# A delta-rule attention with two feed-forward blocks: loads reordered, the last group routed in parts, token marks loaded with the rows

### What does this kernel compute?

```python
batch, n_heads, seq, head_dim = (4, 8, 768, 48)       # attention
for t in range(S):
    kt, vt, bt = (k_n[:, :, t], v[:, :, t], beta[:, :, t, None])
    y[:, :, t] = np.einsum('bhd,bhde->bhe', q[:, :, t], state)
    v_old = np.einsum('bhde,bhd->bhe', state, kt)
    state = state + bt[:, :, :, None] * np.einsum('bhd,bhe->bhde', kt, vt - v_old)
# 3072 tokens of 384: dense block (d_ff 2048)
h = x @ w_in
g = np.maximum(0.01 * h, h)
x = g @ w_out
# experts: E = 8, F = 1024
logits = x @ w_gate
e_idx = np.argmax(logits, axis=1)
gate_w = probs[np.arange(N), e_idx]
eom = 1.0 / (1.0 + np.exp(-(x @ w_output_gate)))
for e in range(E):
    mask = e_idx == e
    h = np.maximum(x[mask] @ w1[e], 0.0)
    out[mask] = gate_w[mask, None] * eom[mask, e, None] * (h @ w2[e])
```

### What does the change do?

- Weights: all loads of dense weights move to the sync engine's queue and are cut in pieces, two under way at a time; `w_out_t` first, then after the keys of group 1 `w_in`, then after the first output transfers `w_out`. The values of group 1 come after them.
- Prologue: the diagonal scores of group 1 no longer stand inside the first solve but behind the first outputs. The key scores and the state update of group 1 move from before the first dense piece to between such pieces.
- Queries: `load_qt(g + 2)` is issued ahead of both `move_y` of group g+1. The first half of the first `move_y` is issued by two engines.
- Last group: gated, ranked and scattered in two parts, three batches and then one. The plan of tiles has 11 steps in place of 15, the pads are scattered after three of them, and each engine reads the counts of expert 0 ahead.
- Marks: weight and token number come with the rows (386 columns in place of 384) and are copied aside; the `cid` transfer is gone. ScalarE in place of VectorE copies the rows out of PSUM.

```diff
+PARTS = [(g, 0, B) for g in range(NG - 1)] + [(NG - 1, 0, B - 1), (NG - 1, B - 1, B)]
-PLAN = 7 + NE
+PLAN = 11
+FIRST_MOVES = 5
...
     if g == 0:
+        mlp(3.9)
+        for s in range(4):
+            out.append(("k", 1, s))
+            if s % 2:
+                mlp(2.6)
+        out.append(("state", 0, 0))
         for s in range(4):
             if s % 2 == 0:
-                mlp(5.2)
+                mlp(2.6)
             out.append(("q", 1, s))
...
+    if g == NG - 1:
+        last = PIECES - NF1
+        out.extend(("mlp", g, i) for i in range(n, last + 2))
+        out.append(("gate", g, 0))
+        out.extend(("mlp", g, i) for i in range(last + 2, last + 7))
+        out.append(("rank", g, 0))
+        n = last + 7
...
+            def load_halves(dst, src, loaded):
+
+                for i in range(2 * KD):
+                    k, f = i // 2, slice(i % 2 * F1 // 2, (i % 2 + 1) * F1 // 2)
+                    if i >= 2:
+                        wait(loaded[i % 2], 16 * (i // 2))
+                    sp.dma_start(dst[:, k, f], src[k * P:(k + 1) * P, f]).then_inc(loaded[i % 2], 16)
...
             load_qt(0)
+            sp.dma_start(wroute[:, :, :], w_route.rearrange("(k p) n -> p k n", p=P)).then_inc(route_loaded, 16)
+            load_halves(woutT, w_out_t, woutT_loaded)
             load_rows(v_sb[0], v_rows, 0, v_loaded[0])
...
-            load_rows(k_sb, k_rows, 0, k_loaded)
-            load_rows(v_sb[1], v_rows, 1, v_loaded[1])
             wait(q_mm, 4)
             load_kt(1)
+            load_halves(win, w_in, win_loaded)
             load_qt(1)
-            move_y(0, 0)
-            move_y(0, 1)
+            load_rows(k_sb, k_rows, 0, k_loaded)
+            move_y(sp, 0, 0, XT_PARTS[:FIRST_MOVES])
+            move_y(sp, 0, 1, XT_PARTS)
+            for i in range(4):
+                f = slice(i * NF1 // 4, (i + 1) * NF1 // 4)
+                if i >= 2:
+                    wait(wout_loaded[i % 2], 16 * (i // 2))
+                sp.dma_start(wout[:, f, 0:DM], w_out.rearrange("(f p) n -> p f n", p=P)[:, f, :]).then_inc(wout_loaded[i % 2], 16)
+            load_rows(v_sb[1], v_rows, 1, v_loaded[1])
...
-                move_y(g + 1, 0)
-                move_y(g + 1, 1)
                 if g + 2 < NG:
+                    wait(out_mm, 2 * (g + 1) + 1)
                     load_qt(g + 2)
+                for half in range(2):
+                    move_y(sp, g + 1, half, XT_PARTS)
...
-                    sp.wait_ge(transposed, i + 1)
-                    sp.dma_start(xrow, slots[bass.ds(j * P + e * REGION, P), 0:DM]).then_inc(tile_loaded, 16)
+                    sp.wait_ge(mark_copied, i + 1)
+                    sp.dma_start(xrow, slots[bass.ds(j * P + e * REGION, P), :]).then_inc(tile_loaded, 16)
...
-                    pool.dma_start(cid[:, :], slots[bass.ds(j * P + e * REGION, P), DM:ROW]).then_inc(cid_loaded, 16)
-                    pool.wait_ge(cid_loaded, i * 16 + 16)
                     pool.wait_ge(y_ready, i + 1)
...
-                    dve.wait_ge(cid_loaded, i * 16 + 16)
+                    dve.wait_ge(mark_copied, i + 2)
+                    dve.wait_ge(y_free, i + 1)
+                    dve.tensor_copy(token[:, :], mark[:, 1:2])
+                    dve.tensor_copy(weight[:, :], mark[:, 0:1]).then_inc(mark_taken, 1)
...
             for s in range(STAGES):
                 solve(0, s)
-                if s == 2:
-                    diag_scores(1)
             outputs(0)
-            for s in range(4):
-                k_scores(1, s)
-            new_state(0)
+            diag_scores(1)
```

More of the change, by code:

```diff
@@ L53 @@
 GATED = 7
-GATE = GATED + B + 8
+PARTS = [(g, 0, B) for g in range(NG - 1)] + [(NG - 1, 0, B - 1), (NG - 1, B - 1, B)]
+GATE = 12
+ASSIGN = [hi - lo + 3 for _, lo, hi in PARTS]
+ROUTED = [sum(GATE + n for n in ASSIGN[:i]) for i in range(len(PARTS) + 1)]
 NORM = 9
-PLAN = 7 + NE
+PLAN = 11
 XT_PARTS = [(h, lo, hi) for h in range(H) for lo, hi in
@@ L164, in build @@
         h2 = tiles[:, 0:NF2 * P].rearrange("p (m t) -> p m t", m=NF2)
-        xrow = tiles[:, 1024:1024 + DM]
+        xrow = tiles[:, 1024:1024 + ROW]
         xt2 = tiles[:, 1536:1536 + DM].rearrange("p (k t) -> p k t", k=KD)
         y_sb = tiles[:, 2048:2048 + DM]
-        cid = sb("cid", [P, 2])
+        mark = sb("mark", [P, 2])
+        weight = sb("weight", [P, 1])
+        token = sb("token", [P, 1], I32)
         late_sizes = dict(ht=NF1 * PAIR_T, xt1=KD * B * P, rows=B * ROW)
@@ L217, in build @@
         ntile = sb("ntile", [P, NE])
+        ntile2 = sb("ntile2", [P, NE])
         ends_i = sb("ends_i", [P, NE], I32)
@@ L274, in invert, with move_y, rank_bank @@
                 done += 2
+        def move_y(eng, g, half, parts):
+            eng.wait_ge(y_copied, 2 * g + half + 1)
+            eng.sem_inc(passed if g or half or parts[0] == XT_PARTS[0] else act_passed, 1)
+            for h, lo, hi in parts:
+                p0 = (h // PAIRS) * HI + lo - h * D
+                src = yt[p0:p0 + hi - lo, :, :].rearrange("p (b r) t -> p b r t", b=B)
+                dst = xt[g % 2][lo % P:lo % P + hi - lo, lo // P, :].rearrange("p (b t) -> p b t", b=B)
+                eng.dma_start(dst[:, 2 * half:2 * half + 2, :],
+                              src[:, 2 * half:2 * half + 2, h % PAIRS, :]).then_inc(xt_loaded[half], 16)
+        def rank_bank(i):
+            return x2p[:, 1, :] if i < NG - 1 else hp[:, 0, :]
         def experts_tiles(eng, e):
@@ L357, in _ @@
                 sp.dma_start(w2_sb[e], w2[e].rearrange("(m p) n -> p m n", p=P)).then_inc(w_loaded[e], 16)
+            sp.wait_ge(plan_step, PLAN)
+            first_tiles = experts_tiles(sp, 0)
             sp.wait_ge(rows_scattered, 16 * B * NG)
@@ L363, in _ @@
                     sp.wait_ge(pads_scattered[e], 16 if e == 0 else 16 * (NE - 1))
-                count, end = experts_tiles(sp, e)
+                count, end = first_tiles if e == 0 else experts_tiles(sp, e)
                 with sp.Fori(0, count) as j:
                     i = j + begin
-                    sp.wait_ge(transposed, i + 1)
-                    sp.dma_start(xrow, slots[bass.ds(j * P + e * REGION, P), 0:DM]).then_inc(tile_loaded, 16)
+                    sp.wait_ge(mark_copied, i + 1)
+                    sp.dma_start(xrow, slots[bass.ds(j * P + e * REGION, P), :]).then_inc(tile_loaded, 16)
                 begin = end
-            sp.wait_ge(transposed, begin + 1)
-            sp.dma_start(xrow, slots[(NE - 1) * REGION:(NE - 1) * REGION + P, 0:DM]).then_inc(tile_loaded, 16)
+            sp.wait_ge(mark_copied, begin + 1)
+            sp.dma_start(xrow, slots[(NE - 1) * REGION:(NE - 1) * REGION + P, :]).then_inc(tile_loaded, 16)
             sp.wait_ge(tile_loaded, begin * 16 + 16)
@@ L405, in scale_v, with scatter_rows @@
                 pool.tensor_tensor(vv, vv, nrm_rows[:, :].unsqueeze(2).broadcast_to([P, U, D]), ALU.mult).then_inc(v_scaled, 1)
-            def scatter_rows(g):
-                pool.wait_ge(gate_step, GATE * (g + 1))
+            def scatter_rows(i):
+                g, lo, hi = PARTS[i]
+                pool.wait_ge(gate_step, ROUTED[i + 1])
+                pool.wait_ge(x2_copied, B * g + hi)
                 pool.sem_inc(pool_passed, 1)
-                for s in range(B):
+                for s in range(lo, hi):
                     pool.indirect_dma_start(slots[:, :], bass.IndirectOffsetOnAxis(slot_i[:, s:s + 1].bitcast(U32), 0),
@@ L431, in _ @@
                 scatter_rows(g)
-            pool.wait_ge(plan_step, PLAN)
+            scatter_rows(NG)
+            pool.wait_ge(plan_step, 3)
             for e in range(NE):
@@ L436, in _ @@
                                         padrows[:, :], None).then_inc(pads_scattered[min(e, 1)], 16)
+            pool.wait_ge(plan_step, PLAN)
+            first_tiles = experts_tiles(pool, 0)
+            pool.sem_inc(y_free, 1)
             begin = 0
@@ L440, in _ @@
                     pool.wait_ge(pads_scattered[e], 16 if e == 0 else 16 * (NE - 1))
[L441 removed]
+                count, end = first_tiles if e == 0 else experts_tiles(pool, e)
                 with pool.Fori(0, count) as j:
                     i = j + begin
[L444 to L445 removed]
                     pool.wait_ge(y_ready, i + 1)
                     pool.sem_inc(pool_passed, 1)
[L448 removed]
+                    pool.indirect_dma_start(out, bass.IndirectOffsetOnAxis(token[:, 0:1].bitcast(U32), 0), y_sb, None,
                                             bounds_check=N - 1, oob_is_err=False).then_inc(stored, 16)
                     pool.wait_ge(stored, i * 16 + 16)
[L451 removed]
+                    pool.sem_inc(y_free, 1)
                 begin = end
@@ L476, in solve, with copy_y @@
                                  att[blk, 2 * half + 1, 0:RH * D]).then_inc(w_copied[1], 1)
[L478 to L484, removed]
+            def copy_y(g, half):
+                if g >= 1:
+                    act.wait_ge(xt_loaded[half], XT_DMAS * g)
```

(141 more changed lines are left out.)

57 lines of the change are left out of this document (7 added, 50 removed).

### Where does the old version spend its time?

The page is one execution under the profiler, slowest core; times in us unless marked ns, Lnnn a source line. Parts: engine busy times, 40 slices in busy tenths (PEclk is TensorE's granted clock), DMA queues, the critical chain, the costliest instruction groups (busy, mean ns, idle before and its releaser), DMA issues.

```text
span 1177.1 us, 23832 instructions
## 1 busy us (share of the span) xinstructions
PE 1086.3 (92%) x10349; PEld 851.6 (72%) x10349; DVE 317.4 (27%) x710; ACT 167.3 (14%) x302; POOL 299.8 (25%) x447
## 2 busy tenths in 40 slices
PE   5879999899799998999899999999398999999996
PEld 5868687587586876687686877767186778878874
DVE  4833151262232523152232511311201101111110
ACT  2412022020211120021211111101000000000000
POOL 0308401840570118210580100100312211111111
PEclk7659999898899998999999999999699999999998
DMA  9913010420500214020200019200234331011110
GB/s 238 260 30 82 0 30 21 89 55 3 107 2 1 56 26 85 1 56 3 55 1 1 29 28 380 75 1 1 80 140 147 137 139 38 28 34 40 33 34 17
DMA packets 65864, 75.90 MB, mean 64 GB/s; under 512 B 23807, under 2 KB 54241, under 8 KB 64976
## 3 DMA queue, kind: packets, MB, share of 16 engines
q1 hardware_dynamic: 54704, 41.47, 14.6%
q0 software_dynamic: 7808, 23.66, 5.6%
q10 hardware_dynamic: 3264, 9.46, 2.5%
HBM read 58.54 MB, written 11.83 MB: 60 GB/s over the span
## 4 chain that ended last, share of the span: by engine, by line
PE 76%; SPq 10%; DMA 8%; issue 3%; DVE 1%; POOL 1%; ACT 1%; POOLq 0%; DVEq 0%; ACTq 0%
PE hp L923 22%; PE x2p L939 20%; PE hp L1038 10%; PE x2p L1028 9%; SPq L316 5%; DMA cid<-slots 3%; PE att L881 3%; PE att L872 3%; SPq L301 2%; PE att L815 2%; DMA arena<-in_qt 2%; PE att L892 2%; SPq L289 2%; PE att L847 2%; DMA out<-arena,cid 1%
## 5 line engine op out<-in xcount | busy, mean ns | idle before, releaser
L939 PE MATMUL x2p<-wout,late 128*128 128x400 f32 x768 | 273.4, 510 | 0.0
L939 PEld LDWEIGHTS x2p<-wout,late 128*128 128x128 f32 x768 | 144.9, 193 | 104.5 <-issue 5.2
L1028 PEld LDWEIGHTS x2p<-arena 128*128 128x128 f32 x1344 | 156.0, 194 | 8.4 <-ACT arena L551 1.3
L1028 PE MATMUL x2p<-arena 128*128 128x128 f32 x1344 | 156.3, 277 | 0.9 <-ACT arena L551 0.9
L1038 PE MATMUL hp<-arena 128*128 128x384 f32 x448 | 149.5, 487 | 7.2 <-DVE arena L781 7.2
L923 PE MATMUL hp<-arena,win 128*128 128x256 f32 x576 | 130.8, 383 | 1.6 <-DMA arena<-arena 1.6
L923 PE MATMUL hp<-late,win 128*128 128x256 f32 x576 | 128.6, 381 | 0.0
L1038 PEld LDWEIGHTS hp<-arena 128*128 128x128 f32 x448 | 83.0, 190 | 60.0 <-DVE arena L781 8.1
L493 ACT COPY late<-hp 128x512 f32<-128x512 f32 x96 | 56.2, 585 | 468.5 <-PE hp L923 468.5
L923 PEld LDWEIGHTS hp<-arena,win 128*128 128x128 f32 x576 | 107.7, 190 | 17.5 <-issue 1.7
L923 PEld LDWEIGHTS hp<-late,win 128*128 128x128 f32 x576 | 108.5, 190 | 16.1
(11 more groups left out here) (126 smaller groups left out, 805.2 us busy)
## 6 DMA issues: line engine op xcount, KB each, us to landing
arena<-in_w SPq DMA_DIRECT2D x8, 1536.0 KB, 16.9
arena<-in_w POOLq DMA_DIRECT2D x8, 1536.0 KB, 8.9
arena<-slots SPq DMA_DIRECT2D x29, 192.0 KB, 2.3
arena<-in_qt SPq DMA_DIRECT2D x12, 384.0 KB, 6.4
late<-in_w_out_t ACTq DMA_DIRECT2D x1, 3072.0 KB, 21.5
win<-in_w_in ACTq DMA_DIRECT2D x1, 3072.0 KB, 30.5
wout<-in_w_out ACTq DMA_DIRECT2D x1, 3072.0 KB, 46.6
arena<-in_kt SPq DMA_DIRECT2D x7, 384.0 KB, 4.6
```

The costliest lines, as they stand in the source:

```text
L939: ins = pe.matmul(x2p[:, t, 0:DM + NL], ht[:, f, t * P:(t + 1) * P], wout[:, f, :], start=(f == 0), stop=(f == NF1 - 1))
L1028: ins = pe.matmul(x2p[:, m // 4, (m % 4) * P:(m % 4 + 1) * P], w1_sb[e % NW][:, k, m * P:(m + 1) * P], xt2[:, k, :], start=(k == 0), stop= ...
```

### What were the times without the change?

| what | before |
|---|---|
| time, median of 3 (lowest to highest) | 1180.29 us (1179.96 to 1180.66) |
| the profiled execution: time, span | 1179.11 us, 1177.1 us |
| TensorE busy (PE), share of the span | 1086.3 us, 92% |
| VectorE, ScalarE, GpSimd busy | 317.4, 167.3, 299.8 us |
| granted TensorE clock, mean; in 30 to 60 us; 60 to 90 us; 330 to 630 us | 0.942; 0.62; 0.53; 0.97 |
| DMA share in 0 to 30 us; 30 to 60 us; 60 to 90 us | 1.01; 0.95; 0.14 |
| one set of 32 score matmuls (L815) at full clock | 1.99 us |
| one scatter of rows on GpSimd (L411), mean | 998 ns |
| one transfer of the output layout (L316), issue to issue | about 0.65 us |
| two issues of large expert weights on GpSimd's queue, to landing | 8.9 us (median) |

### What was predicted before the run?

The prediction took TensorE, busy for 92% of the span, to bound the kernel; 22 + 4 + 9 + 7 + 7 = 49 us, of which it kept 47, gave 1133 us, 8 times in 10 between 1119 and 1149 us.

### Did it help?

New time over old: 0.972, so faster.

The changed kernel takes 1146.81 us (median of 4 runs, 1145.26 to 1149.67) against 1180.12 us of the kernel before in the same comparison: ratio 0.972, 95% interval 0.970 to 0.974, so 33 us faster, where 47 us were forecast. The time lies inside the forecast's range of 1119 to 1149 us, near its slow end.

The account below looks back on a forecast made before the run.

Parts of the forecast that it names:

- three places: Steady groups (22 us and 4 for the clock), dense block to experts (about 7 us), expert loop (about 7 us).
- The term for the clock: Steady groups: perhaps 4 us more, as the granted clock dips less around the waits for queries.
- its terms, 15 and 3 less 10: Prologue: outputs end some 15 us sooner, split transfers save 3 us, moved matmuls cost 10 us; net about 9.
- the first solve stand for the keys of group 1: Prologue: the first solve waited for group 1's keys, landed at 59.2 us; diagonal scores waited 9.0 and about 5 us.
- the 18 that the forecast added up: Prologue, up to the first dense piece: outputs some 15 us sooner and 3 us saved by split transfers.
- The moved key scores and state update: Prologue: four sets of key scores of 2 us and the state update, 10 us together, now stand between dense pieces.
- the way to end slower: Prologue: group 1's values, loaded last, delay GpSimd's inversion, and weight pieces delay the first dense piece; about 1190 us.
- the two harms named there: Prologue: TensorE stands at the second solve for the late inversion; the first dense piece comes beyond 150 us.
- The handoff to the experts: Last dense matmul to first transpose, 19 us: three scatters, four short VectorE pairs and reading counts leave; about 7 us.
- The expert loop: Experts: late marks held up VectorE and TensorE waited 7.2 us; with marks in the rows about 7 us go.
- the prologue's term: Prologue: a net gain of about 9 us.
- the other three terms: Queries with their clock (22 and 4 us), handoff to the experts (7 us) and expert loop (7 us).

### Why was the prediction right in three places and wrong in the prologue?

The main cause of the measured gain is the order of two loads: with the queries issued ahead of the output transfers, and nothing else changed, the kernel took 1153.4 us against 1181.1 us, 27.7 us of the 33 us. The changed kernel took 1146.8 us where 1133 us were forecast, and 1119 to 1149 us as the range. The forecast gave the queries 26 us: 22 for the wait of the score matmuls and 4 for the clock. The wait of 22.2 us went whole, as forecast. The term for the clock was too small: the same dense and attention matmuls were busy for 11.0 us less, at a granted clock of 0.99 in place of 0.96 and 0.97. After one of the waits, of 5.24 us, the clock had been at 0.50, the lower of its two levels, for 3.6 us. The idle time fell by 19.1 us and not 22, mainly for a new wait of 2.6 us on VectorE. That the whole came within 2 us of the forecast is partly luck: the 7 us that the clock gave beyond it were offset by these 3 us and by 2.6 us more in the handoff and the expert loop, which this edit doesn't touch. The Trainium skill, "TensorE: Matmul & The Clock Gate", Part 1, says of the clock that "the default state is throttled, and activity releases the throttle"; the trace agrees: the granted clock was 0.70 up to the first dense piece, with TensorE busy for 66.3 of 85.0 us, and 0.99 in the steady groups, busy for 566.9 of 574.9 us.

The prologue was forecast to give 9 us (its terms, 15 and 3 less 10, make 8) and cost 10.4: with the prologue of before put back, the changed kernel took 1136.4 us in place of 1146.8. The step that failed is that values loaded last were put at nothing in the sum. In order, the steps of the forecast:

- The forecast had the first solve stand for the keys of group 1, with waits of the diagonal scores of 9.0 us and about 5 us. Only the 5.1 us stood in the first solve, and nothing in the profile ends that pause; the wait that the keys ended was 0.2 us. The wait of 9.0 us was at 10 to 19 us, for the diagonals of group 0, and is still there after (7.6 us). It was read from a sum over the span, without its place in time. So the outputs began 11.2 us sooner (72.3 against 83.5 us) and not some 15. From there to the first dense piece 1.2 us were saved (13.8 to 12.7 us) and not 3: the diagonal scores now stand in this gap, and the piece waited 1.4 us for VectorE's transposition of them. It stood 12.3 us sooner in place of the 18 that the forecast added up, and that figure scatters: three other kernels with this prologue, one of them with the values early, had the piece at 84.7, 87.4 and 88.2 us in place of 85.0, the two later ones behind longer pauses in the first solve.
- The moved key scores and state update were put at 10 us, as four sets of 2 us and the update. They took 5.8 us (twice 2.06 us and 1.65 us), as a row of 2 us holds two of the four sets. What the forecast left out is the clock: with the values loaded early, TensorE was busy for 8.3 us more between the first dense piece and group 1 than with the old prologue (136.5 against 128.1 us), 2.3 us of it in the same dense matmuls, at a granted clock of 0.73 in place of 1.00 in the first 5.6 us.
- The late values were named as the way to end slower and left out of the sum. Of the two harms named there, a first dense piece beyond 150 us did not come (85.0 us), and the other did, a TensorE that stands at the second solve: the values landed at 111.2 us behind w_out, though the norms were there at 87.6 us, GpSimd's scaling and inversion began 24 us late, and TensorE stood 12.3 us at the second solve. From the norms on, scaling and inversion take 43.6 us and VectorE's part behind them 3.0 us, so with values in time all would have been ready at 134.2 us, 11.6 us before the solve was due (145.8 us); 23.8 us of lateness less these 11.6 are the wait. The durations stood in the trace of the kernel before, where GpSimd took 45.6 us for the same work (87.5 to 133.1 us) and the solve came 17 us behind it; what the forecast lacked was a sum of them with the time at which the values would land. With the values issued ahead of the output transfers, and nothing else changed, that wait went and the kernel took 1138.0 us in place of 1146.8. Even then it is no faster than with the old prologue (1136.4 us), so 9 us would have been too much without them as well: in the trace 10.6 us sooner at the first dense piece are followed by 8.1 us more up to group 1.

The handoff to the experts was forecast at 7 us; up to the first transpose it became 6.9 us shorter (19.0 to 12.1 us), up to the first w2 matmul 6.0. Routing the last group in one part again took 5.0 us of that back in the trace; the rest, about 2 us, is put down to the counts read ahead and the pads' earlier start, which were not run apart, so this is not shown.

The expert loop was forecast at 7 us and became 8.6 us shorter (316.9 to 308.3 us). The forecast had it that marks loaded by a transfer of their own come late and hold up VectorE's ReLU of the next tile, for which TensorE waits. With them loaded so again and the rest of the change kept, the loop took 321.2 us and this wait was back: the mechanism is shown, marks that arrive behind 3 MB of expert weights (9.4 us, against 1.9 us with nothing ahead). The wait itself was 8.4 us there, and lower clock another 4.0 us.

In sum, from runs and stretches: 28 for the queries, 6 for the handoff and 9 for the loop, less 10 for the prologue, are the 33 us; the forecast's 47 had the prologue's term with the wrong sign. That the time still fell inside the range is owed to the range's width and to the other three terms, which came to 43 us in place of 40.

### What carries over to other kernels?

Issue what TensorE waits for next ahead of small transfers that have a whole stage to land; moving the queries' loads gave five sixths of this gain. When loads are put in a new order, work out for each one when its consumer starts and how long the chain behind it is (here values, scaling, inversion, solve: over 44 us), as the load that looks least urgent may feed the longest chain. A wait in a table that sums over the span must be placed in time before it is given to a stage, and a row of several matmuls matched to the calls in the code before it is multiplied.

### What did the runs show of the hardware?

A wait taken away gave back more than itself: with the queries early, 19.1 us of idle time went and 11.0 us of busy time besides, as the granted clock rose to 0.99; with the marks late, 8.4 us of waits in the experts brought 4.0 us of busy time. After a wait of 5.24 us the granted clock was 0.50 and 32 score matmuls took 3.79 us in place of 2.06; after one of 3.08 us it was 0.50 for 4 us and 16 matmuls took 8.43 us in place of 5.33, but after others of 1.79 and 2.15 us they took 5.43 us. A transfer of 1 KB took 9.4 us right behind 3 MB in the same queue and 1.9 us with nothing ahead.
